# Channel mixing in blocks of 512 tokens, attention products in quarters of the array

## What was changed

Channel mixing goes through nine blocks of 512 tokens, across the batches, in place of eight times 256 and 320. Token mixing's results of a batch are split between two blocks (UA, UB), and u is held in two buffers. The queries and keys are no longer spread with zeros: each head's scores of one chunk are one 64x64 product, whose rows of the array are those of the head in its pair and whose output partitions are those of the chunk; the values are made in the same way, from values loaded by chunk and head parity. Scores and values of a tile take halves of the same two banks, and the values of tile t and the scores of tile t+1 stand in a row. The first batch's token mixing begins between its attention jobs (MP), GpSimd no longer clears buffers nor scales the first probabilities, and it adds the low part of the residual. The loops over batches and over pairs are unrolled. VectorE turns the keys of tile t+1 right behind the shift of tile t's scores, into a single buffer (two before), and scales all probabilities itself. The second phase's products are unchanged.

```diff
+    BW = 512
+    NB = B * S // BW
+    assert NB * BW == B * S and NB == B + 1 and S - BW == REM
...
-    SLOTS = 2 * KF
-    SIDE = {0: [("U1", 0), ("U1", 1)], 1: [("U1", 2), ("U1", 3)], 2: [("TQ", 0)], 3: [("SC", 0)], 4: [("TQ", 1)],
-            5: [("PT", 0), ("SC", 1)], 6: [("PV", 0)], 7: [("TQ", 2)],
-            8: [("PT", 1), ("SC", 2)], 9: [("PV", 1)], 10: [("TQ", 3)],
-            11: [("PT", 2), ("SC", 3)], 12: [("PV", 2)], 13: [("TQ", 4)],
-            14: [("PT", 3), ("SC", 4)], 15: [("PV", 3)],
...
+    def share(kind, b):
+        cut = BW - REM * b
+        return (0, cut, b, REM * b) if kind == "UA" else (cut, S, b + 1, 0)
+    GROUPS = [("up", 0), ("up", 1)]
+    for f in range(KF):
+        GROUPS += [("down", f)] + ([("up", f + 2)] if f + 2 < KF else [])
+    NG = len(GROUPS)
+    PLAN = {0: "TQ.0", 1: "SC.0", 3: "PT.0 TQ.1", 6: "PV.0 SC.1", 8: "PT.1 TQ.2", 9: "PV.1 SC.2", 11: "PT.2 TQ.3",
+            12: "PV.2 SC.3", 14: "PT.3 TQ.4", 15: "PV.3 SC.4", 17: "PT.4", 18: "PV.4",
+            19: "M.0", 20: "M.1", 21: "UA.0 UA.1", 22: "UA.2 UA.3"}
+    REST = {4: "UB.0 UB.1", 5: "UB.2 UB.3"}
+    SPATIAL = {9: "WT.0", 10: "WT.1", 11: "WT.2", 12: "WT.3", 13: "WT.4", 14: "WR.0", 15: "WR.1"}
+    def behind(j, g):
+        if j > B - 1:
+            return []
+        side = jobs(j, REST.get(g, ""))
+        if j < B - 1:
+            return side + jobs(j + 1, PLAN.get(g, ""))
+        return side + jobs(0, SPATIAL.get(g, ""))
+    PRO_PE = jobs(0, "TQ.0 TK.0 TQ.1 TK.1 SC.0 TQ.2 TK.2 SC.1 PT.0 TQ.3 TK.3 PV.0 SC.2 PT.1 TQ.4 TK.4 PV.1 SC.3 PT.2 "
+                     "PV.2 SC.4 PT.3 MP.0 PV.3 PT.4 MP.1 PV.4 MP.2 MP.3 M.0 M.1 UA.0 UA.1 UA.2 UA.3")
...
+    WARM = {("TQ", 0): 9, ("TQ", 1): 6, ("TQ", 2): 8}
...
+    BANKS = {}
+    turn_of = [("Q", 0), ("Q", 1), ("SC", 0), ("Q", 2), ("SC", 1), ("PT", 0), ("Q", 3), ("PV", 0), ("SC", 2),
+               ("PT", 1), ("Q", 4), ("PV", 1), ("SC", 3), ("PT", 2), ("PV", 2), ("SC", 4), ("PT", 3), ("PV", 3),
+               ("PT", 4), ("PV", 4), ("UA", 0), ("UA", 2)]
+    for n, (kind, t) in enumerate(turn_of):
+        a, c = ((0, 1), (4, 5), (6, 7))[n % 3]
+        if kind == "Q":
+            BANKS["TQ", 0, t], BANKS["TK", 0, t] = (a,), (c,)
+        elif kind == "UA":
+            BANKS["UA", 0, t], BANKS["UA", 0, t + 1] = (a,), (c,)
+        else:
+            BANKS[kind, 0, t] = (a,) if kind == "PT" else (a, c)
+    BANKS["M", 0, 0], BANKS["M", 0, 1] = (2,), (3,)
+    for job in SEQ[len(PRO):]:
+        one = {"TQ": 1, "PT": 0}.get(job[0], job[2] % 2)
+        BANKS[job] = (0, 1) if job[0] in ("SC", "PV") else (one,)
...
+    def beside(b, t):
+        return b > 0 and 0 <= t < KS
...
+        def emptied(job):
+            kind, b, t = job
+            if kind == "TQ":
+                return q_t_ready, tile_no(b, t) + 1
+            if kind == "TK":
+                return k_t_ready, tile_no(b, t) + 1
+            if kind == "SC":
+                return shifted, tile_no(b, t) + 1
+            if kind == "PT":
+                return p_t_ready, tile_no(b, t) + 1
+            return part_lo, parts[job]
...
+            def load_v(b, t):
+                for h2 in range(2):
+                    for a in range(rows(t) // CHUNK):
+                        s0 = t * P + a * CHUNK
+                        src = v_in[b, :, s0:s0 + CHUNK, :].rearrange("(g e) s d -> e s g d", e=2)
+                        sp.dma_start(v_tile(b, t)[h2 * CHUNK:(h2 + 1) * CHUNK, :, a, :],
+                                     src[h2, :, :, :]).then_inc((v_loaded if b > 0 else v_first)[t], DMA)
...
-            nc.gpsimd.memset(q_t[:, :, :, :], 0.0).then_inc(ident_ready, 1)
-            nc.gpsimd.memset(p_t[:, :, :], 0.0).then_inc(ident_ready, 1)
-            nc.gpsimd.memset(p_t_odd[:, :, :], 0.0).then_inc(p_t_clear, 1)
-            for t in range(NT):
-                pool.wait_ge(rec_done, t + 1)
-                dst = prob[:, t % 2, :, :, :].rearrange("p g a k -> p (g a) k")
-                n = 2 * PAIRS
-                if t == KS:
-                    dst, n = dst[:, 0:n:2, :], PAIRS
-                nc.gpsimd.tensor_tensor(dst, dst, srec[:, 0:n].unsqueeze(2).to_broadcast([P, n, CHUNK]),
-                                        ALU.mult).then_inc(prob_ready, 1)
 
...
+            def add_low(j):
+                for c in range(KC):
+                    pool.wait_ge(acc_free, KC * j + c + 1)
+                    nc.gpsimd.tensor_tensor(x2[j % 2][:, c, :], x2[j % 2][:, c, :], ul[j % 2][:, c, :].bitcast(F32),
+                                            ALU.add).then_inc(x2_ready, 1)
...
+            def side_job(job):
+                kind, b, t = job
+                act.wait_ge(side_full, number["SC", b, t + 1] if kind == "PV" and beside(b, t) else number[job])
...
+            def turn(b, t):
+                before = (b, t - 1) if t > 0 else (b - 1, KS)
+                dve.wait_ge(side_full, number[("SC",) + before])
+                dve.wait_ge(k_loaded[t], b * (4 * PAIRS * DMA))
+                nc.vector.transpose(k_t[:, :, 0:rows(t)].bitcast(U32),
+                                    blocks(kn, b, t).bitcast(U32).rearrange("p (g s) -> p g s", g=PAIRS)
                                     ).then_inc(k_t_ready, 1)
 
-            def softmax_shift(i, t, idx):
-                dve.wait_ge(side_full, side_tally.at(i, idx + 1))
-                b = bank_of(i, idx)
-                src = side_bank[b][:, :].rearrange("p (g k) -> p g k", k=CHUNK)
-                dst = prob[:, t % 2, :, :, :].rearrange("p g a k -> p (g a) k")
-                n = 2 * PAIRS
-                if t == KS:
-                    src, dst, n = src[:, 0:n:2, :], dst[:, 0:n:2, :], PAIRS
-                nc.vector.reduce_max(smax[:, 0:n], src, AX_X).then_inc(score_max, 1)
-                dve.wait_ge(score_max, tile_tally.at(i, t + 1))
-                nc.vector.tensor_tensor(dst, src, smax[:, 0:n].unsqueeze(2).to_broadcast([P, n, CHUNK]),
...
+            for j in range(NB):
+                if j > 0:
+                    residual(j - 1)
+                for g, (kind, f) in enumerate(GROUPS):
+                    if kind == "up":
+                        hidden(j, f)
+                    if j == 0 and g == 1:
+                        turn(1, 0)
+                    for job in behind(j, g - 1) if g > 0 else []:
                         if job[0] == "SC":
-                            softmax_norm(i, job[1])
-                    for job in table.get(s, []):
-                        side(i, job)
-                    if not last and s in TURN:
-                        turn(i, TURN[s])
-                if last:
-                    for piece in range(X2_PIECES):
-                        split_x2(0, piece)
-                residual(i, 1)
-                residual_low(i, 1)
-                if last:
-                    for b in range(4, 8):
-                        dve.sem_inc(free[b], 1)
-            for kind, t in PRO_DVE:
-                if kind == "NO":
-                    softmax_norm(None, t)
-                else:
-                    side(None, ("SC" if kind == "SH" else kind, t))
-            hidden(0, 0)
-            hidden(1, 1)
-            with dve.Fori(0, B - 1) as i:
-                body(i, SIDE, False)
-            body(B - 1, LAST_SIDE, True)
+                            softmax_norm(job[1], job[2])
+                    for job in behind(j, g):
+                        if job[0] == "SC":
+                            softmax_shift(job[1], job[2])
+                            n = later(job[1], job[2]) + 1
+                            if n < (B - 1) * NT:
+                                turn(1 + n // NT, n % NT)
+                        elif job[0] in TWO_PART:
+                            side_job(job)
...
+            def side_job(job):
+                kind, b, t = job
+                for n in BANKS[job]:
+                    place_ = in_bank[n].index(job)
+                    if place_ > 0 and not (kind == "SC" and beside(b, t - 1)):
+                        pe.wait_ge(*emptied(in_bank[n][place_ - 1]))
...
                 elif kind == "SC":
-                    pe.wait_ge(q_t_ready, tile_tally.at(i, t + 1))
-                    pe.wait_ge(k_t_ready, tile_tally.at(i, t + 1))
+                    pe.wait_ge(q_t_ready, tile_no(b, t) + 1)
+                    pe.wait_ge(k_t_ready, tile_no(b, t) + 1)
+                    two, qt, kt = both(job), q_tile(b, t), k_tile(b, t)
                     for g in range(PAIRS):
-                        for a in range(2 if t < KS else 1):
-                            c0 = (2 * g + a) * CHUNK
-                            last = nc.tensor.matmul(bank[:, c0:c0 + CHUNK], q_t[:, t % 2, g, a, :],
-                                                    k_t[:, t % 2, g, a * CHUNK:(a + 1) * CHUNK], start=True, stop=True)
+                        for e in range(2):
+                            for a in range(n // CHUNK):
```

(128 more changed lines are left out.)

721 lines of the change are left out of this document (306 added, 415 removed), and 2 rows, old and new, of the table SIDE.

## The program it belongs to

```python
# attention within chunks of 64 tokens
scores = (q_c @ k_c^T) / sqrt(D);  scores -= max(scores)
attn = exp(scores);  attn /= sum(attn) + 1e-9
x = (attn @ v_c)                      # -> (B, S, 512)
# first mixer
h = relu(x^T @ w_tok1) @ w_tok2       # 576 -> 256 -> 576 over tokens
u = x + h^T
x2 = u + relu(u @ w_ch1) @ w_ch2      # 512 -> 1536 -> 512 over channels
# second mixer
h = relu(x2 @ w_in);  a, g = h[..., :512], h[..., 512:]
g = (g - mean(g)) / sqrt(var(g) + 1e-6)
out = (a * (w_spatial @ g + b_spatial)) @ w_out
```

## The kernel as it stood

| | |
|---|---|
| time, median of 3 runs | 1360.96 us (1359.4 to 1361.09) |
| the profiled execution, its own time | 1359.22 us |
| span of its trace | 1357.4 us |
| TensorE matmul busy | 1343.2 us, 99% |
| VectorE, ScalarE, GpSimd busy | 528.3, 418.6, 64.2 us |
| chain that ended last | PE 99%, issue 1% |

### Profiler output for the unedited kernel

How to read it: one execution, slowest core, us unless ns; L and a number is a source line. 1 busy time by engine, 2 the same in 40 slices (tenths; PEclk the granted TensorE clock), 3 DMA queues, 4 the chain that set the end, 5 groups by cost and what they waited for, 6 DMA issues and landing times.

```text
span 1357.4 us, 26091 instructions
## 1 busy us (share of the span) xinstructions
PE 1343.2 (99%) x9485; PEld 1291.7 (95%) x9485; DVE 528.3 (39%) x1167; ACT 418.6 (31%) x843; POOL 64.2 (5%) x45
## 2 busy tenths in 40 slices
PE   9999999999999999999999999999999999999998
PEld 9999999999999999999999999999998998998997
DVE  3343234234224324423432342234563463463461
ACT  6532133123213312321321331123433433433332
POOL 3800000000000000000000000122000000000000
PEclk9999999999999999999999999999999999999999
DMA  9523021212302211220230210312021021021002
GB/s 251 127 53 67 21 42 42 40 38 40 66 22 44 54 26 43 55 45 25 53 67 21 42 34 1 130 47 90 1 87 55 0 76 63 0 70 70 1 1 70
DMA packets 183429, 70.57 MB, mean 52 GB/s; under 512 B 159184, under 2 KB 171088, under 8 KB 183312
## 3 DMA queue, kind: packets, MB, share of 16 engines
q1 hardware_dynamic: 183312, 68.98, 20.2%
HBM read 50.05 MB, written 18.87 MB: 51 GB/s over the span
## 4 chain that ended last, share of the span: by engine, by line
PE 99%; issue 1%; ACT 0%; POOL 0%; POOLq 0%
PE bank L1053 31%; PE bank L1206 23%; PE bank L1188 23%; PE bank L1131 5%; PE bank L1115 5%; PE bank L1071 4%; PE bank L1144 3%; PE bank L1106 1%; PE bank L1079 1%; PE bank L1122 1%; PE bank L1225 1%; PE bank L1149 0%; PE bank L1148 0%; PE bank L1082 0%; PE bank L1165 0%
## 5 line engine op out<-in xcount | busy, mean ns | idle before, releaser
L832 DVE SCALAR_TENSOR_TENSOR hidl<-bank,hidh 128x256 fp32r<-128x256 f32 (+1 forms) x192 | 88.0, 458 | 438.6 <-ACT hidh L649 438.6
L1206 PE MATMUL bank<-hidh,w2h 128*128 128x256 f32 (+1 forms) x768 | 237.1, 309 | 0.0
L1188 PE MATMUL bank<-uh,w1h 128*128 128x256 f32 (+1 forms) x768 | 228.3, 297 | 7.8 <-issue 7.8
L1188 PE MATMUL bank<-uh,w1l 128*128 128x256 f32 (+1 forms) x768 | 227.3, 296 | 0.0
L1188 PE MATMUL bank<-ul,w1h 128*128 128x256 f32 (+1 forms) x768 | 227.3, 296 | 0.0
L1206 PE MATMUL bank<-hidh,w2l 128*128 128x256 f32 (+1 forms) x768 | 227.1, 296 | 0.0
L1206 PE MATMUL bank<-hidl,w2h 128*128 128x256 f32 (+1 forms) x768 | 226.7, 295 | 0.0
L649 ACT ACTIVATE hidh<-bank 128x256 fp32r<-128x256 f32 (+1 forms) x192 | 78.9, 411 | 456.6 <-PE bank L1188 456.6
L1188 PEld LDWEIGHTS bank<-uh,w1h 128*128 128x128 f32 x768 | 145.8, 190 | 9.9 <-issue 9.3
L1206 PEld LDWEIGHTS bank<-hidh,w2h 128*128 128x128 f32 x768 | 145.4, 189 | 1.6
L1206 PEld LDWEIGHTS bank<-hidl,w2h 128*128 128x128 f32 x768 | 145.6, 190 | 0.5
(11 more groups left out here) (158 smaller groups left out, 2356.7 us busy)
## 6 DMA issues: line engine op xcount, KB each, us to landing
x2l_raw<-x_scratch SPq DMA_DIRECT2D x32, 256.0 KB, 4.3
out<-out_tile SPq DMA_DIRECT2D x32, 256.0 KB, 2.0
qn<-in_q SPq DMA_DIRECT2D x30, 256.0 KB, 3.2
vn<-in_v SPq DMA_DIRECT2D x30, 256.0 KB, 3.9
kn<-in_k SPq DMA_DIRECT2D x448, 16.0 KB, 1.7
x_scratch<-x_half SPq DMA_DIRECT2D x8, 640.0 KB, 4.2
x_scratch<-x_half SPq DMA_DIRECT2D x8, 512.0 KB, 3.3
w1l_raw<-in_moe_w_ch SPq DMA_DIRECT2D x6, 512.0 KB, 9.1
```

The lines of the kernel that those rows point to most:

```text
L832: return nc.vector.scalar_tensor_tensor(lo, src, 0.0, hi.bitcast(F32), op0=ALU.max, op1=ALU.subtract)
L1188: last = nc.tensor.matmul(hid_bank[g % 2][:, 0:width(h)], w, x, start=(c == 0 and e == 0), stop=(c == KC - 1 and e == 2))
L1206: last = nc.tensor.matmul(acc_bank[c][:, 0:n], w, x, start=(f == 0 and e == 0), stop=(f == KF - 1 and e == len(ops) - 1))
```

## A guess before measuring

The prediction took TensorE, busy in 99% of the span, to bound the kernel. Its terms, -18 - 43 - 8 - 4 + 16 = -57 us, gave 1304 us, range 1268 to 1338 us.

## Timing with the edit

The edit saved 4.7% of the run time.

The changed kernel takes 1296.72 us (median of 4 runs, 1295.56 to 1298.33) against 1360.66 us before in the same runs: a ratio of 0.9532, 95% interval 0.9516 to 0.9549, 64 us less. The profiled execution's span is 1295.6 us, 61.8 us under the 1357.4 us of before.

What follows compares the result with a forecast made beforehand.

Steps and rivals of the forecast that it cites:

- Size of that term: Scores and values jobs: 1.1 us each with small products, about 9 in each of 8 batches saving 0.6 us, 43 us.
- Blocks of 512 columns: Channel mixing: 288 products of 512 columns a block, nine blocks, 594 us in place of 614 us; 18 us less in the sum.
- The loops: Unrolled loops over batches and pairs: the 7.8 us in which TensorE waited for issue should go, 8 us in the sum.
- Waits for the softmax: Blocks, after scores 1 and 3: VectorE's chain of about 7 us outlasts TensorE's two groups; 1 us charged twice a batch.
- Narrow products: Block shares of a batch: something charged for narrow products, within the 16 us that also covers the softmax waits.
- The start: Ahead of channel mixing: no zeroing and token mixing begun in gaps may give 4 us.
- the slower outcome: Attention: quarters one after another plus switching, +14 us or more; softmax waits 30 us; about 1385 us; slower given 0.05.

## Afterwards

### Why the total was right and some of its terms were not

The forecast was 1304 us with a range of 1268 to 1338 us; the kernel takes 1296.7 us. The direction and the total held, and the total in part by luck, since errors of either sign offset each other. Term by term:

- **Main cause.** The gain is the attention products, cut so that four quarters of TensorE's array work at once. A full tile's scores or values took 1.70 us by eight products of the whole array; sixteen products of 64x64 take 0.52 us (values) and 0.58 us (scores). With products of the old number and size put back into the changed kernel (which then does not compute attention) it took 1372.9 us in place of 1296.7, in a single run: the quarters are worth 76 us, more than the net gain of 64 us. With the same small products in another order, four in a row for one quarter, a pair of jobs took 2.62 us in place of 1.09, and the kernel 1353.0 us, again in a single run. So the gain is overlap between quarters, not the smaller size alone. The Trainium skill, "TensorEngine Tiling (Array Packing)", section "Key Properties", says that different tiles of the array can execute weight loads and products in parallel. The two orders agree with it.
- **Size of that term: mis-sized, 26 us too small in the blocks alone.** The prediction took 1.1 us a job, between one after another (1.9 us) and four at once (0.5 us), and so 43 us. The full jobs measured 0.52 and 0.58 us, near the lower end, and scores and values fell by 69 us in the blocks and 8 us in the first batch. The lower end was on the page of before: 0.06 us a record of one quarter, divided by four.
- **Blocks of 512 columns: about right.** The prediction had 18 us for fewer, longer products. (Its text says 17 for a pace of 0.119 us, which its own numbers make 18, the value in its sum.) From record to record channel mixing fell by 11.9 us. Without the waits, 7.8 us at the loops' turns before and 13.6 us for probabilities and keys after, that is 17.7 us. Counting alone would promise more: a product of 256 columns is followed after 0.120 us, one of 512 after 0.227 us, which leaves 13 ns beside the columns, and 2016 products fewer at 13 ns are 27 us. With the first of a hidden group's two products cut in halves again (1296 more) the kernel took 12.5 us more, about 12 ns each once the waits that it shortened are added. The 9 us between 27 and 18 were not taken apart; some of it is in records at the border to other jobs, which in the changed kernel are often followed after 0.31 to 0.34 us.
- **The loops: as predicted.** 7.8 us of waiting for issue at the six turns of the loop are gone.
- **Waits for the softmax: right place and size, one link wrong.** The prediction charged 1 us twice a batch, behind two of the scores jobs, for VectorE's queue: 14 waits of 0.8 us, 11.5 us in all, are there. It counted a hidden group and the turn of the keys into the chain. The hidden group is in it, the turn is not. With the turn moved behind the normalisation the waits were the same (1297.8 us, 11.4 us of waits): VectorE was idle behind the turn, waiting for the next hidden group, which its program puts ahead of the normalisation. With those two exchanged the waits were gone and the blocks took 14.2 us less.
- **Narrow products: left at next to nothing.** The 16 us charged for all new costs were used up by those waits. In the trace the products that make u cost 10.5 us more than before, 88.5 in place of 78.0 us for the same tokens. A batch's share of a block is 64 to 512 columns wide, where it was 256 or 320, and among these products one of 64, 128 or 192 columns is followed after 0.10, 0.11 or 0.12 us on the mean, nearly as late as one of 256 (0.13 us).
- **The start: wrong sign.** The prediction gave 4 us for the zeroing that falls away and for token mixing begun in gaps; channel mixing starts 12.6 us later. The traces show several things that can delay it. The values of a tile come by four issues of 0.7 to 0.8 us in the issuing queue in place of one of about 1.2 us, and one tile sooner, so the fourth tile's queries were issued at 11.48 us and not at 7.35 us, and TensorE waits 2.2 us for loads. VectorE and ScalarE take a tile's values only behind the next tile's softmax, and TensorE waits 8.9 us for those banks. TensorE's granted clock, full before, is at half (1.2 GHz) from about 17 to 37 us, behind waits for probabilities and loads. And ahead of channel mixing stand 8.5 us of products that make u for 512 tokens, where 4.4 us made it for 256; a wait of 1.6 us for token mixing's low part is new as well. Taking a tile's values ahead of the next softmax moved the start by 0, idle products in TensorE's waits by 0.7 us, issuing all queries and keys ahead of the values by 3.5 us, all three by 6.7 us (51.56 us). Since kernels with an untouched first batch start channel mixing anywhere between 56.5 and 58.3 us, only the last of these is well clear of chance. How the 12.6 us divide among the causes is not shown.

In sum, the attention term was 26 us too small in the blocks, the start 17 us too good (with 8 us of attention's gain already in it), and the waits and narrow products about 5 us too small. The balance is 4 to 5 us more gain than forecast, and the trace's gain, 61.8 us, is that much over the forecast 57. The range had room for all of it. The account by which the prediction reached 1385 us for the slower outcome does not add up either: the terms that it names give 1380 us with its -25 us for the rest, and 1375 us with the -30 us that its own sum has there.

Not settled: what stands between the 27 us by count and the 18 us measured in channel mixing, and how the late start divides among its causes.

### What to carry to other kernels

Where a product uses a quarter of the array, issue products of different quarters in turn: the order alone was worth 56 us here. Price a new way of loading by the number of loads in the queue that issues them, not by the bytes alone: 256 KB by four issues took 2.7 to 3.3 us of that queue, by one 1.2 to 1.3 us. Look at the start by itself, and run it more than once: each remedy alone moved it by 3.5 us or less, hardly more than it varies, and all three by 6.7 us. Where blocks cut a batch's tokens unevenly, price the narrow products: below 256 columns they were hardly any cheaper here. In an in-order queue what matters is what stands ahead of the awaited step and waits itself; a step that fills idle time costs nothing.

### What the runs showed of the hardware that was not expected

- Records of 64x64 float32 products: 16 to 18 ns apart on the mean with four quarters in turn, about 36 ns with two (the last tile's scores, 16 records in 0.57 us), 41 ns with four in a row for each quarter, 60 ns with one quarter alone, against 106 ns for the whole array with the same 64 columns. Each quarter by itself keeps to 58 to 60 ns a record. So a short job of two quarters takes as long as a full one of four (0.57 and 0.58 us).
- Going from products of the whole array to quarters costs about 0.1 us: the record ahead takes 0.32 us, where the one ahead of float32 products of the whole array takes 0.22 us (323.44 to 323.66). The way back costs hardly more than any end of float32 products: 0.34 us for the first record behind quarters, 0.32 us behind the whole array (327.15 to 327.47).
- Among the products that make u, one of 64, 128 or 192 columns is followed after 0.10, 0.11 or 0.12 us on the mean and one of 256 after 0.13 us, so a quarter of the columns saves little. Two of 64 columns:

```profile
78.43 0.28 PE L1073 MATMUL side<-t2l,mh 128*128 128x64 f32 x1
78.55 0.28 PE L1073 MATMUL side<-t2h,ml 128*128 128x64 f32 x1
```

- One wait was followed by a dip of the clock. Behind the wait of 2.1 us for the keys at 64 us the products of channel mixing went from 0.23 to 0.43 us apart between 68.3 and 71.2 us:

```profile
64.01 0.39 PE L1163 MATMUL hid<-uh_a,w1l 128*128 128x512 f32 x1
66.52 0.69 PE L1105 MATMUL side<-k_t,q_t 64*64 64x64 f32 x32 [2.12 <-DVE k_t L814]
...
69.10 0.63 PE L1178 MATMUL acc<-hidh,w2h 128*128 128x512 f32 x1
69.53 0.63 PE L1178 MATMUL acc<-hidl,w2h 128*128 128x512 f32 x1
```

The mean granted clock of 65 to 70 us was 0.81 and of 70 to 75 us 0.85, between the levels of 2.4 and 1.2 GHz. In seven of the eight other variants the clock dips in the same way behind this wait, in the one with products of the whole array it does not. The 14 waits of 0.8 us in the blocks did nothing of the kind: their stretch has a mean of 1.00.
